# Attention over pairs of heads with a block-diagonal q that four SBUF transfers spread

### Which function is being tuned?

```python
# q, k, v: (4, 8, 576, 64) float32; everything is computed to float32 accuracy
def _attn_ref(q, k, v):
    scores = (1.0 / np.sqrt(64)) * np.matmul(q, k.transpose(0, 1, 3, 2))
    pos = np.arange(576)
    mask = pos[:, None] // 64 >= pos[None, :] // 64      # blocks of 64
    scores = np.where(mask, scores, -1000000000.0)
    attn = np.exp(scores - np.max(scores, axis=-1, keepdims=True))
    attn = attn / (np.sum(attn, axis=-1, keepdims=True) + 1e-09)
    return np.matmul(attn, v)

def reference(...):
    x = attn_out.transpose(0, 2, 1, 3).reshape(2304, 512)
    g = x @ w_gate                                        # 512 x 1536
    x = (g / (1.0 + np.exp(-g)) * (x @ w_val)) @ w_out    # 1536 x 512
    h = x @ w2_in                                         # 512 x 2048
    return np.where(h > 0, h, np.exp(np.minimum(h, 0)) - 1) @ w2_out
```

### What does the change do?

Two heads are handled at once, in nine blocks of 64 query rows. The 128 rows of a score tile are 64 rows of one head and 64 of the other, and the stationary operand is block-diagonal: head 0's q stands on partitions 0 to 63 and columns 0 to 63, head 1's on the other halves, with zeros elsewhere. A block is multiplied with its own keys only, so the mask matmuls are gone; the two parts of q are separate tiles, which makes three products. q is evicted flat into `q_hi_t` and `q_lo_t`, and four transfers from SBUF to SBUF per pair write its 64-column pieces into the block-diagonal tiles. The four wait until the ring entry `t` (the tails of q and k) has been emptied. The reciprocals are transposed once per pair, stored to DRAM and read back over 64 partitions each. The loop of the transfers is unrolled.

```diff
+        S_AT = (0, SPLIT_Q, BANK, BANK + SPLIT_Q, 2 * BANK, 0, BANK, 0, 2 * BANK - S // 2)
+        GROUPS = ((0, 1), (2, 3), (4,), (5,), (6,), (7,), (8,))
+        RING = (("p7", -1, 0), ("p8", -1, 1), ("q", 1, 0), ("p01", 0, 1), ("p23", 0, 2), ("r", -1, 0), ("t", 1, 1),
+                ("p4", 0, 2), ("k", 1, 0), ("p5", 0, 1), ("p6", 0, 2))
...
+            def spread_q(n):
+                sp.wait_ge(w_out, emptied("t", n))
+                at_least(sp, s_done, NG_S * (n - 1))
...
+                for t, spread in ((q_hi_t, q_hi[n % 2]), (q_lo_t, q_lo[n % 2])):
+                    for h in range(2):
+                        sp.dma_start(spread[half(h), :, half(h)].bitcast(FP32),
+                                     t[half(h), :].bitcast(FP32).rearrange("p (b q) -> p b q", q=BLOCK)).then_inc(q_spread, 16)
...
+            for n in range(-1, PAIRS + 1):
+                if n + 2 < PAIRS:
+                    load_q(n + 2)
+                if n > 0:
                     move(n - 1, 0)
+                    store_rcp(n - 1)
+                    move(n - 1, 1)
+                if n + 2 < PAIRS:
+                    load_tails(n + 2)
+                if n + 1 < PAIRS:
+                    spread_q(n + 1)
+                if n + 1 < NU0 + NRAW:
+                    load_units(n + 1, n + 2)
+                if n > 0:
+                    spread_rcp(n - 1)
+                if n + 2 < PAIRS:
+                    load_k(n + 2)
+                    load_v(n + 2)
...
+            def scores(n, par, i):
...
+                    pe.wait_ge(w_out, emptied("k", n))
+                    pe.wait_ge(q_spread, 64 * (n + 1))
+                at_least(pe, p_done, NB * n + (-1, 0, 0, 2, 4, 6, 7)[i])
+                for b in GROUPS[i]:
+                    if b < NB - 1:
+                        parts = [(S_AT[b], 0, max(SPLIT_Q, keys(b)))]
+                    else:
+                        parts = [(S_AT[b], 0, S // 2), (S_AT[b] + S // 2, S // 2, S)]
+                    for at, k0, k1 in parts:
+                        out = ps_s[:, at:at + k1 - k0]
+                        pe.matmul(out, q_hi[par][:, b, :], k_hi[par][:, k0:k1], start=True, stop=False)
+                        pe.matmul(out, q_hi[par][:, b, :], k_lo[par][:, k0:k1], start=False, stop=False)
+                        last = pe.matmul(out, q_lo[par][:, b, :], k_hi[par][:, k0:k1], start=False, stop=True)
...
+            def period(n, par):            # TensorE
+                scores(n, par, 0)
+                transpose_probs(n - 1, 5)
...
+                transpose_probs(n - 1, 6)
...
+                scores(n, par, 1)
+                scores(n, par, 2)
+                transpose_q(n + 1)
+                scores(n, par, 3)
+                transpose_probs(n, 0)
+                outputs(n - 1, 1 - par, 0, True)
+                transpose_probs(n, 1)
+                transpose_rcp(n - 1)
+                outputs(n - 1, 1 - par, 1, True)
+                scores(n, par, 4)
+                transpose_tails(n + 1)
+                transpose_probs(n, 2)
+                transpose_k(n + 1)
+                scores(n, par, 5)
+                transpose_probs(n, 3)
+                scores(n, par, 6)
+                outputs(n, par, 0, False)
+                transpose_probs(n, 4)
+                outputs(n, par, 1, False)
...
+            def tails_to_hi(n, par):
...
+                act.activation(q_hi_t[:, FULL:S], bank[:, TAIL:P], ACT.Copy, scale=SCALE)
+                act.activation(k_hi[par][:, FULL:S], bank[:, 0:TAIL], ACT.Copy).then_inc(kq_hi_done, 1)
...
+            def period(n, par):            # ScalarE
+                exps(n, par, 0)
+                exps(n, par, 1)
+                probs_to_hi(n - 1, 5)
+                probs_to_hi(n - 1, 6)
...
+                exps(n, par, 2)
+                exps(n, par, 3)
+                exps(n, par, 4)
+                q_to_hi(n + 1)
+                exps(n, par, 5)
+                probs_to_hi(n, 0)
+                outputs_late_out(n - 1, 0)
...
+                probs_to_hi(n, 1)
+                outputs_late_out(n - 1, 1)
...
+                exps(n, par, 6)
+                tails_to_hi(n + 1, 1 - par)
+                probs_to_hi(n, 2)
+                k_to_hi(n + 1, 1 - par)
+                exps(n, par, 7)
+                probs_to_hi(n, 3)
+                exps(n, par, 8)
+                probs_to_hi(n, 4)
+                outputs_early_out(n)
```

More of the change, by code:

```diff
@@ L78, in build_program @@
         raw = sb("raw", [P, NRAW, UNIT], FP32)
-        x_hi = [sb(f"x_hi{c}", [P, KD, CH], FP32R) for c in range(2)]
+        x_hi = [sb("x_hi0", [P, KD, CH], FP32R)]
+        o_scope = ExitStack()
+        o_both = sb("o_both", [P, 2, S], FP32, o_scope)
+        o_scope.close()
+        x_hi.append(sb("x_hi1", [P, KD, CH], FP32R))
         act_t = [sb(f"act_t{c}", [P, CH], FP32) for c in range(2)]
@@ L120, in build_program @@
[L120 to L126, removed]
+        k_nat = sb("k_nat", [P, QT - 1, 2, D], FP32, attn)
+        q_nat = sb("q_nat", [P, QT - 1, 2, D], FP32, attn)
@@ new lines, in build_program @@
+        kq_tail = sb("kq_tail", [P, 2, D], FP32, attn)
+        k_hi, k_lo, q_hi, q_lo = [], [], [], []
+        for c in range(2):
+            k_hi.append(sb(f"k_hi{c}", [P, S], FP32R, attn))
+            k_lo.append(sb(f"k_lo{c}", [P, S], FP32R, attn))
+        for c in range(2):
+            q_hi.append(sb(f"q_hi{c}", [P, NB, P], FP32R, attn))
+            q_lo.append(sb(f"q_lo{c}", [P, NB, P], FP32R, attn))
+        v_nat = sb("v_nat", [P, 2, QT, D], FP32, attn)
+        probs = [sb(f"probs{b}", [P, (b // 2 + 1) * P], FP32, attn) for b in range(NB)]
@@ new lines, in build_program @@
+        PT = 33
+        pt_hi = sb("pt_hi", [P, PT, P], FP32R, attn)
+        pt_lo = sb("pt_lo", [P, PT, P], FP32R, attn)
+        v_both = [sb(f"v_both{c}", [P, 2, QT, P], FP32R, attn) for c in range(2)]
+        o_sum = sb("o_sum", [P, S], FP32, attn)
+        rcp_cols = sb("rcp_cols", [P, S], FP32, attn)
+        ident = sb("ident", [P, P], FP32, attn)
+        neg_max = sb("neg_max", [P, NB], FP32, attn)
+        row_sum = [sb(f"row_sum{c}", [P, NB], FP32, attn) for c in range(2)]
+        row_den = sb("row_den", [P, NB], FP32, attn)
@@ L151, in build_program @@
         ps_s = ps("ps_s", 3 * BANK, ps_a)
-        ps_w = [ps(f"ps_w{g}", BANK, ps_a) for g in range(3)]
+        ps_w = ps("ps_w", 3 * BANK, ps_a)
         ps_o = ps("ps_o", 2 * BANK, ps_a)
@@ L180, in build_program @@
[L180 to L190, removed]
@@ L218, in pair_before @@
[L218 to L237, removed]
@@ L239, in prob_tile, with keys @@
[L239 to L245, removed]
+        S_AT = (0, SPLIT_Q, BANK, BANK + SPLIT_Q, 2 * BANK, 0, BANK, 0, 2 * BANK - S // 2)
+        GROUPS = ((0, 1), (2, 3), (4,), (5,), (6,), (7,), (8,))
+        NG_S = len(GROUPS)
+        def keys(b):
+            return (b + 1) * BLOCK
@@ new lines, in half, with other, here, periods @@
+        def half(h):
+            return slice(0, D) if h == 0 else slice(D, P)
+        def other(h):
+            return half(1 - h)
+        def here(n):
+            return not isinstance(n, int) or 0 <= n < PAIRS
+        def periods(engine, period):
+            period(-1, 1)
+            period(0, 0)
+            period(1, 1)
+            with engine.Fori(1, PAIRS // 2 - 1) as m:
+                period(2 * m, 0)
+                period(2 * m + 1, 1)
+            period(PAIRS - 2, 0)
+            period(PAIRS - 1, 1)
+            period(PAIRS, 0)
@@ new lines, in p_src, with p_dst @@
+        def p_src(i):
+            blocks = GROUPS[i]
+            tiles = sum(key_tiles(b) for b in blocks)
+            return w_cols(P_NAMES[i], tiles * P)
+        def p_dst(t, i):
+            if i == 0:
+                return t[:, EARLY:EARLY + 2, :]
+            if i == 1:
+                return t[:, EARLY:EARLY + 8, :].rearrange("p (j b) q -> p b j q", b=4)[:, 2:4, :, :]
+            b = GROUPS[i][0]
+            return t[:, 0:EARLY, :].rearrange("p (j b) q -> p j b q", b=5)[:, 0:key_tiles(b), b - 4, :]
@@ new lines, in _, with row, full_tiles, tail @@
+            sp.sem_inc(y_free, 16)
+            def row(n):
+                return (n % B) * H + 2 * (n // B)
+            def full_tiles(rows, n):
+                return rows[row(n):row(n) + 2, 0:FULL, :].rearrange("h (t p) d -> p t h d", p=P)
+            def tail(rows, n):
+                return rows[row(n):row(n) + 2, FULL:S, :].rearrange("h s d -> s h d")
+            def load_k(n):
+                at_least(sp, kq_done, 3 * (n - 1) + 3)
+                for h in range(2):
+                    sp.dma_start(k_nat[:, :, h, :], full_tiles(k_rows, n)[:, :, h, :]).then_inc(k_in, 16)
@@ L411, in _ @@
-            pair(0)
-            pair(1, gates=(GUP, 2 * GUP), late_gates=(0, GUP))
-            for n in range(2, NU0 // GUP):
-                pair(n, (n * GUP, (n + 1) * GUP))
-            with sp.Fori(NU0 // GUP, PAIRS) as n:
-                pair(n)
```

(228 more changed lines are left out.)

621 lines of the change are left out of this document (198 added, 423 removed).

### What does the profiler show before the change?

How to read it: one execution, slowest core, us unless ns; L and a number is a source line. 1 busy time by engine, 2 the same in 40 slices (tenths; PEclk the granted TensorE clock), 3 DMA queues, 4 the chain that set the end, 5 groups by cost and what they waited for, 6 DMA issues and landing times.

```text
span 1106.8 us, 18528 instructions
## 1 busy us (share of the span) xinstructions
PE 1092.4 (99%) x6434; PEld 1027.2 (93%) x6434; DVE 509.7 (46%) x1035; ACT 439.8 (40%) x1061; POOL 230.2 (21%) x255
## 2 busy tenths in 40 slices
PE   8999999999999999999999999999999999999998
PEld 7899888988999999999999999889999999999997
DVE  7999999974223233232332232443333333333332
ACT  6999999974322121121121123532223222232212
POOL 4877555585400000000000004550000000000000
PEclk9999999999999999999999999999999999999999
DMA  7665555533200000000000002320000000000000
GB/s 171 152 156 128 128 123 121 116 98 107 95 1 1 1 1 1 1 2 1 1 1 1 1 20 77 105 77 16 14 1 29 1 29 0 0 28 0 29 1 28
DMA packets 111013, 51.47 MB, mean 47 GB/s; under 512 B 97968, under 2 KB 97968, under 8 KB 110960
## 3 DMA queue, kind: packets, MB, share of 16 engines
q1 hardware_dynamic: 110960, 50.73, 17.5%
HBM read 41.42 MB, written 4.72 MB: 42 GB/s over the span
## 4 chain that ended last, share of the span: by engine, by line
PE 95%; ACT 1%; DVE 1%; POOL 1%; DMA 1%; issue 1%; SPq 0%; ACTq 0%
PE ps_h L726 26%; PE ps_y L802 18%; PE ps_h L818 17%; PE ps_y L749 13%; PE ps_o L687 5%; PE ps_w L646 4%; PE ps_s L626 4%; PE ps_s L632 4%; PE ps_w L596 1%; PE ps_w L586 1%; PE ps_w L658 1%; PE ps_s L630 1%; POOL Wv L568 0%; DMA raw<-in_moe_w_val 0%; SPq L348 0%
## 5 line engine op out<-in xcount | busy, mean ns | idle before, releaser
L802 PE MATMUL ps_y<-Wo,Wg 128*128 128x512 f32 x648 | 161.6, 394 | 1.6 <-DVE Wg L1159 1.6
L1142 DVE TENSOR_TENSOR act_t<-ps_h,act_t 128x384 f32<-128x384 f32 x72 | 40.1, 558 | 263.4 <-ACT act_t L948 263.4
L993 ACT ACTIVATE act_t<-ps_h 128x384 f32<-128x384 f32 x96 | 47.2, 492 | 276.5 <-PE ps_h L818 274.2
L726 PE MATMUL ps_h<-x_hi,Wg 128*128 128x384 f32 x576 | 146.4, 335 | 2.9 <-POOL Wv L568 2.4
L1174 DVE TENSOR_SCALAR act_t<-act_t 128x384 f32<-128x384 f32 x96 | 37.2, 387 | 243.5 <-ACT act_t L993 243.5
L818 PE MATMUL ps_h<-x_hi,Wv 128*128 128x384 f32 x576 | 147.3, 336 | 0.0
L726 PE MATMUL ps_h<-x_hi,Wv 128*128 128x384 f32 x576 | 146.2, 334 | 0.4 <-issue 0.4
L749 PE MATMUL ps_y<-u_hi,Wo 128*128 128x384 f32 x576 | 146.2, 334 | 0.1
L802 PEld LDWEIGHTS ps_y<-Wo,Wg 128*128 128x128 f32 x648 | 120.3, 188 | 24.9 <-DVE Wg L1159 2.9
L948 ACT ACTIVATE act_t<-ps_h 128x384 f32<-128x384 f32 x72 | 35.4, 491 | 246.6 <-PE ps_h L726 246.6
L818 PEld LDWEIGHTS ps_h<-x_hi,Wv 128*128 128x128 f32 x576 | 105.9, 188 | 6.1
(11 more groups left out here) (99 smaller groups left out, 1965.9 us busy)
## 6 DMA issues: line engine op xcount, KB each, us to landing
k_nat<-in_k SPq DMA_DIRECT2D x64, 128.0 KB, 2.5
q_nat<-in_q SPq DMA_DIRECT2D x64, 128.0 KB, 2.7
raw<-in_moe_w_out SPq DMA_DIRECT2D x28, 256.0 KB, 2.7
o_sum<-o_both SPq DMA_DIRECT2D x31, 144.0 KB, 2.3
v_nat<-in_v SPq DMA_DIRECT2D x32, 128.0 KB, 2.3
raw<-in_moe_w_in SPq DMA_DIRECT2D x16, 256.0 KB, 2.4
out<-y_sb SPq DMA_DIRECT2D x5, 768.0 KB, 3.5
raw<-in_moe_w_gate SPq DMA_DIRECT2D x12, 256.0 KB, 2.9
```

The source lines that it names most:

```text
L726: last = pe.matmul(dst[:, 0:CH], in_cols(slots, part, kt, f), x, start=(kt == 0 and i == 0), stop=(kt == KD - 1 and i == 2))
L802: last = pe.matmul(ps_y[:, t * BANK:(t + 1) * BANK], g[f % NG][:, toks], w[part], start=(f == 0 and i == 0), stop=(f == NF2 - 1 and i == 2))
L993: act.activation(act_t[f % 2][:, :], ps_h[f % NG][:, 0:CH], ACT.Exp).then_inc(e_done, 1)
```

### What were the times without the change?

| what | value |
|---|---|
| time, median of 3 runs | 1110.23 us (1108.17 to 1110.73) |
| span of the profiled execution | 1106.8 us |
| busy: PE, DVE, ACT, POOL, whole span | 1092.4, 509.7, 439.8, 230.2 us |
| 180 to 220 us (attention): PE, DVE, ACT busy | 39.97, 37.82, 37.29 of 40 us |
| the same stretch: DMA share, moved | 0.51, 115 GB/s |
| granted TensorE clock, whole span | full speed in all 40 slices |
| a copy of 64 columns out of PSUM | ACT 222 ns (L861), DVE 225 ns (L1054) |

### What happened to the run time?

Change in run time: +6.1%.

The changed kernel takes 1177.7 us in the median (1177.3 to 1178.41), the kernel before 1110.36 us beside it: a ratio of 1.0609, 95% interval 1.0594 to 1.0624. It is 67 us slower, where 8 us were predicted.

A forecast was written before the change was run, and what follows sets the result against it. TensorE was taken to bound the attention at 14.5 us per pair; an added loop through the DMA queue of about 14.8 us costs 0.3 us more per pair, about 5 us, plus some 3 us at the start: 1118 us, range 1090 to 1142.

The forecast's parts named there:

- the ring through the transfers: Attention: next pair's first scores wait for q's spread, which waits for the tails' eviction; about 14.8 us per pair, 0.3 more.
- ScalarE and VectorE ... stop binding: Attention: ScalarE and VectorE, both over 90% busy, lose about a fifth and a quarter of their work and no longer bind.
- The spread's ring: Attention: loop through the DMA queue from a pair's first scores to the next pair's, 14.6 us, with handoffs about 14.8 us.
- 8.1 us of TensorE's work: First scores to tails' transposes: 21 transposes 2.3, seven blocks' scores 3.1, both late outputs 2 x 1.35 us.
- 2.5 us for a maximum, an exponential, four copies and handoffs: Between TensorE's work and the spread: maximum and exponential under 0.7 us each, four short copies about 0.9 us, plus handoffs.
- 4.2 us for the spread: Four transfers of 144 KB in a row, in 256-byte pieces, estimated at 4.2 us from the queue's 115 GB/s.
- In the later stages nothing moves: Stages after the attention: the change was taken to leave their time as it was.
- The 3 us at the start: Start of the attention: the first scores wait for a spread too, some 3 us more.

### Why was the prediction wrong?

**Main cause.** The changed kernel's time is set by waits between engines that depend on each other in a ring, and two such rings tie at about 18 us per pair of heads, against 14.64 us per pair before. One is ScalarE and VectorE taking turns; the other is the spread of q. With the spread taken out of TensorE's way alone the kernel took 1172.1 us (17.94 us per pair); with only VectorE's order changed, so that maxima come ahead of low parts, 1174.9 us (18.13 us); with both 1154.6 us (16.94 us). Against 1177.7 us each alone wins 3 to 6 us, both together 23 us; then a third ring, the reading back of the reciprocals, stands close behind at some 17 us. Sixteen pairs at 18.29 instead of 14.64 us are 58 of the 67 us.

**The direction was right, for half of the reason.** The prediction saw the ring through the transfers and forecast slower, 1118 us in a range from 1090 to 1142. The measured 1177.7 us lies far outside.

**The step that failed: "ScalarE and VectorE ... stop binding".** It read their load, which did fall: in the same 40 us VectorE was busy 22 instead of 38 us and ScalarE 23 instead of 37. But it took less work for less time. Both engines run their programs in order, and in the new order nearly every maximum stands behind a low part that needs the high part ScalarE is just making, while ScalarE's next exponential needs that maximum. ScalarE waited 7.5 us per pair for maxima (82.4 us from 60 to 260 us), VectorE 5.5 us for high parts. With the spread already early, the new order won another 17.5 us, from 1172.1 to 1154.6 us.

**The spread's ring was mis-sized in each term.** Predicted were 8.1 us of TensorE's work, 2.5 us for a maximum, an exponential, four copies and handoffs, 4.2 us for the spread: 14.8 us. In a pair of 18.8 us, from the first scores at 156.76 us to the next at 175.56 us, they measured 10.1, 3.0 and 5.6 us.

- TensorE, from the first scores to the tails' transpose, 10.1 us in place of 8.1 us: the sum counted its work alone, but on the way it also waits for VectorE's low parts, so this ring leans on the other one. In the pair before, whose granted clock was 1.00 throughout, the same way took 9.75 us (138.91 to 148.66 us) with these two waits in it:

```profile
142.47 0.65 PE L571 MATMUL ps_w<-ident,q_nat 128*128 128x128 f32 x4 [0.41 <-DVE pt_lo L1052]
...
146.52 0.33 PE L637 MATMUL ps_w<-ident,row_rcp 128*128 128x128 f32 x1 [0.86 <-DVE q_lo_t L1019]
```

  In the pair of 18.8 us only a wait of 0.24 us of this kind is left, and a lower clock filled the time. TensorE started it after 2.45 us of idle time (the profile names an exponential, but the wait is for several semaphores, and it is gone from the list where the spread alone was moved ahead), and nine transposes took 1.72 us from start to start where they take 1.0 us at full rate. Their rows, and the stretch from 158 to 161 us with a granted clock of 0.50:

```profile
156.76 0.38 PE L614 MATMUL ps_s<-k_hi,q_hi 128*128 128x256 f32 x1 [2.45 <-ACT probs L842]
...
157.57 2.07 PE L627 MATMUL ps_w<-ident,probs 128*128 128x128 f32 x9
159.29 0.56 PE L614 MATMUL ps_s<-k_hi,q_hi 128*128 128x256 f32 x1
```

```profile
158.00:161.00 3.00, 3.00 (x16) 3.00 (x15) 1.48 (x3) 1.94 (x6) 1.29 (x1) 0.50 1.05 209
```

  In the next pair, after 2.93 us, nine transposes took 1.92 us, 0.21 us each, half the rate of 0.11 us before: the lower of the two clock levels, 1.2 instead of 2.4 GHz. The granted clock averaged 0.89 and 0.94 in the two stretches of 40 us from 140 to 220 us; in the kernel before it was 1.00 in both. The Trainium skill (TensorE: Matmul & The Clock Gate, "What's actually happening") says that the gate gives half rate to an engine that was little busy of late; the trace agrees with its 0.21 against 0.11 us.

  The clock explains little of the loss. Six of the fourteen pairs in the middle kept a granted clock of 1.00, after idle times of 2.4 to 2.9 us like those of the others, and took 17.8 to 18.2 us, 18.04 us in the mean; the other eight, at 0.84 to 0.91, took 18.47 us. That is some 0.25 of the 3.65 us per pair, 4 of the 67 us. With the spread alone moved ahead, pairs at 1.00 and at about 0.90 took the same 17.7 to 18.2 us. One pair of either kind (length, busy times, granted clock, DMA share, GB/s):

```profile
84.26:102.41 18.15, 13.14 (x94) 11.56 (x94) 9.99 (x22) 10.24 (x32) 8.96 (x10) 1.00 0.56 123
175.56:194.48 18.92, 15.41 (x94) 14.30 (x94) 10.03 (x22) 10.43 (x32) 8.96 (x10) 0.84 0.54 124
```

  With the rings shortened to 15.27 us per pair the granted clock was 1.00 again.
- The short work between: the maximum started 0.8 us after its scores, as VectorE was still at a low part and the copy of the reciprocals.
- The spread: the four issues go out one after the other at 0.64 us each, behind two loads of tails, and the last transfer lands 2.84 us after its issue. The prediction took the issue as free and priced only the bytes and one landing.

The Trainium skill (DMA: Bandwidth & Descriptors, "Rules for kernel authors") advises to issue a transfer early, compute, and wait late. The run with the spread issued early does that, and TensorE's waits for it are gone in its trace; it won only 5.6 us, because the other ring was as long.

**"In the later stages nothing moves" was wrong too.** The new program loads the fourth tile of the first value weights behind the last pair's moves and its reciprocals, so TensorE idled 8.08 us at the end of the attention, where the kernel before lost 0.40 us there. With that load alone moved ahead, on top of the other edits, the kernel went from 1132.1 to 1125.5 us. The 3 us at the start were about right: the first scores came 4.3 us later.

**The reading back of the reciprocals** was not in the prediction. It is no part of the 67 us as far as the traces show: in the changed kernel GpSimd waits 3.2 us per pair for it, but VectorE has no wait for GpSimd among its listed ones. Reading earlier was not run on the changed kernel alone. It became the next ring when the first two were broken, and moving the read ahead of four transfers and a weight load won 22.5 us, from 1154.6 to 1132.1 us.

**What stays open.** With all edits a pair takes 15.27 us, though TensorE's busy time in it is only 12.9 us (33.77 / 40 x 15.27) and ScalarE's 10.7 us. ScalarE still waits 34.9 us for maxima in 160 us. No run here showed whether another order would bring the pair below the 14.64 us of before, so whether the smaller amount of work can ever be cashed in was not shown.

### What carries over to other kernels?

When a change takes work from engines that feed each other, count the ring, not the work: write down, in each engine's program order, which instruction waits for which of the other engine, and add up one full turn. An order in which each instruction needs the other engine's last one makes two half-idle engines as slow as one full one; put what the other engine waits for ahead of what waits for it. Where a wait can be broken in two places and each edit alone does nothing, try both together before giving up either; and price a transfer in a ring by its issue time and by what stands ahead of it in the queue, not by its bytes alone.

### What was not expected of the hardware?

- Each transfer of 144 KB in pieces of 256 bytes held the issuing engine for 0.64 us, so four in a row took 2.6 us to issue; one row of 2,304 bytes on each of 64 partitions, the same bytes, took 0.48 us.
- From SBUF to SBUF these pieces took about as long to land as loads from DRAM: 2.6 to 2.7 us in the median, between 2.4 us for q and 3.2 to 3.4 us for v and k.
- TensorE ran at half clock after idle times of 2.45 and 2.93 us within pairs in which it was busy for more than three quarters of the time; in six other pairs with idle times of 2.4 to 2.9 us it kept the full clock.
